# Gathering the second expert's rows by token number in an attention and two-stage expert kernel

## The diff under test

The rows of the second expert (number 1) are gathered from `x_dram` by token numbers, found with a second one-hot product, by two indirect DMAs of GpSimd behind the ten scatters. SyncE's load of these rows goes, and its loads of the second half of expert 1's weights are no longer parted by it. VectorE computes the largest count ahead of the first expert's token numbers and the gate's reciprocal behind the slots; tile counts and ends are computed inside the branch. The matmuls whose result nobody reads become 8 and 4. In the last attention blocks, where there is no turn of probabilities left, the values product is issued ahead of the turn of the block before.

```diff
@@ SyncE
-            sp.wait_ge(m["route_ready"], 4)
+            sp.wait_ge(m["route_ready"], 2)
...
-            stream(1, 1, W2S[:2])
+            stream(1, 1, W2S)
             sp.wait_ge(m["scattered"], 16 * RT)
             sp.wait_ge(m["slots_zeroed"], 16)
-            load_rows(expert_value(sp, off_of, 1, 0, N), "x_rows_loaded")
             sp.dma_start(pay[:, :, :], ...
-            stream(1, 1, W2S[2:])
@@ GpSimd, behind the scatters
+            pool.wait_ge(m["second_id_ready"], 1)
+            pool.wait_ge(m["xT_psum"], 2)
+            for g_ in range(TURNS):
+                pool.indirect_dma_start(x_rows[:, g_, :], None, x_dram[:, :],
+                                        bass.IndirectOffsetOnAxis(second_id[0:ROWS_T, g_:g_ + 1], 0)).then_inc(m["second_loaded"], 16)
@@ VectorE
-            dve.wait_ge(m["ex_done"], 1)
-            then(... c_["sum"] ...); then(... c_["eps"] ...); then(ve.reciprocal(x_nat[:, :, GATE], ...))
+            dve.wait_ge(m["count_ready"], 1)
+            then(ve.tensor_copy(e_["all"][:, :], half[2][:, 0:E1]))
+            ve.tensor_reduce(e_most[:, :], e_["all"][:, :], AX.X, ALU.max).then_inc(m["most_step"], 1)
+            dve.wait_ge(m["most_step"], 1)
+            ve.tensor_copy(most_of[:, :], e_most[:, :]).then_inc(m["most_ready"], 1)
             dve.wait_ge(m["token_psum"], 1)
...
+            then(ve.scalar_tensor_tensor(out=second_slot[:, :], in0=rank[:, :, 1], scalar=1.0, in1=onehot[:, :, 1],
+                                         op0=ALU.add, op1=ALU.mult))
+            for r in range(RT):
+                ve.tensor_scalar(in_first[:, r, :], slot_row[:, :], second_slot[:, r:r + 1], None,
+                                 ALU.is_equal).then_inc(m["second_ready"], 1)
+            dve.wait_ge(m["second_token_psum"], 1)
+            ve.tensor_reduce(second_token[0:ROWS_T, :], ...).then_inc(m["second_step"], 1)
+            dve.wait_ge(m["second_step"], 1)
+            ve.tensor_copy(second_id[0:ROWS_T, :], second_token[0:ROWS_T, :]).then_inc(m["second_id_ready"], 1)
@@ TensorE
-                if out_u is not None:
+                if out_u is not None and turn_u is not None:
                     turn_out(it, out_u)
                 if values_u is not None:
                     values(it, values_u)
+                if out_u is not None and turn_u is None:
+                    turn_out(it, out_u)
...
             pe.wait_ge(lo_done[0], 2)
-            keep_clock_wide(16)
+            keep_clock_wide(8)
+            tokens("second_ready", "second_token_psum")
...
-            for _ in range(8):
+            for _ in range(4):
                 te.matmul(bank[3][:, :], w_hi[0][:, 0:P], w_hi[0][:, 0:512], ...)
```

More of the change, by code:

```diff
@@ L77, in moe_chain_kernel @@
         slot_of = sb("slot_of", [P, RT], I32)
+        second_id = sb("second_id", [P, 2], I32)
         tiles_of = sb("tiles_of", [P, E1], I32)
@@ L128, in moe_chain_kernel @@
             first_slot = sb("first_slot", [P, RT], F32, a)
+            second_slot = sb("second_slot", [P, RT], F32, a)
             in_first = sb("in_first", [P, RT, TOK], BF16, a)
@@ L132, in moe_chain_kernel @@
             first_id = sb("first_id", [P, 2], I32, a)
+            second_token = sb("second_token", [P, 2], F32, a)
             x_first = sb("x_first", [ROWS_T, 2, DM], F32, a)
@@ L179, in moe_chain_kernel @@
             slots_zeroed wg_loaded r_step ex_done onehot_ready rank_ready route_ready scattered payload_in
-            x_stored partial_logits shift_ready counted count_ready first_ready token_psum first_step first_id_ready first_loaded
+            x_stored partial_logits shift_ready counted count_ready first_ready token_psum first_step first_id_ready first_loaded second_ready second_token_psum second_step second_id_ready second_loaded
             hi_done x_rows_loaded xT_psum xT_hi xT_lo h1_psum h1_right h1_sum h1_hi h1_lo x2_psum x2_sum x2_hi x2_lo
@@ L183, in moe_chain_kernel @@
             w1_hi w1_lo w2_hi w2_lo s_step x_summed t_step t_hi t_lo p2_loaded p2_step token_ready out_stored passed
-            pads_zeroed most_step most_ready first_again more_full more_w_hi more_w_lo
+            pads_zeroed most_step most_ready more_ready more_step first_again more_full more_w_hi more_w_lo
             more_x_rows_loaded more_xT_psum more_xT_hi more_xT_lo more_h1_psum more_h1_right more_h1_sum more_h1_hi more_h1_lo
@@ L456, in _ @@
             with any_more(sp):
+                sp.wait_ge(m["more_ready"], 2)
                 sp.wait_ge(m["scattered"], 16 * RT)
@@ L829, in _ @@
             act.reg_mov(K, 0)
-            act.wait_ge(m["route_ready"], 4)
             with any_more(act):
+                act.wait_ge(m["more_ready"], 2)
                 with act.Fori(0, E1) as e:
@@ L849, in _ @@
                 alone(act)
+            act.wait_ge(m["route_ready"], 2)
             x_hi(0)
@@ L1050, in _ @@
                                  ALU.is_equal).then_inc(m["first_ready"], 1)
-            dve.wait_ge(m["ex_done"], 1)
-            then(ve.tensor_reduce(c_["sum"][:, :], r_["ex"][:, :, :], AX.X, ALU.add))
-            then(ve.tensor_scalar(c_["eps"][:, :], c_["sum"][:, :], TINY, None, ALU.add))
-            then(ve.reciprocal(x_nat[:, :, GATE], c_["eps"][:, :]))
+            dve.wait_ge(m["count_ready"], 1)
[3 more added lines that the diff above has]
+            ve.tensor_copy(most_of[:, :], e_most[:, :]).then_inc(m["most_ready"], 1)
             dve.wait_ge(m["token_psum"], 1)
@@ L1060, in _ @@
             ve.tensor_copy(first_id[0:ROWS_T, :], first_token[0:ROWS_T, :]).then_inc(m["first_id_ready"], 1)
-            dve.wait_ge(m["count_ready"], 1)
-            then(ve.tensor_copy(e_["all"][:, :], half[2][:, 0:E1]))
             then(ve.tensor_tensor_scan(e_["incl"][:, :], e_["all"][:, :], e_zero[:, :], 0.0, ALU.add, ALU.add))
@@ L1067, in _ @@
             then(ve.tensor_reduce(c_["pos"][:, :], r_["val"][:, :, :], AX.X, ALU.add))
+            dve.wait_ge(m["ex_done"], 1)
+            then(ve.tensor_reduce(c_["sum"][:, :], r_["ex"][:, :, :], AX.X, ALU.add))
+            then(ve.tensor_scalar(c_["eps"][:, :], c_["sum"][:, :], TINY, None, ALU.add))
+            then(ve.reciprocal(x_nat[:, :, GATE], c_["eps"][:, :]))
             ve.tensor_copy(slot_of[:, :], c_["pos"][:, :]).then_inc(m["route_ready"], 1)
-            ve.tensor_reduce(e_most[:, :], e_["all"][:, :], AX.X, ALU.max).then_inc(m["most_step"], 1)
@@ L1070, in _ @@
             ve.tensor_copy(off_of[:, :], e_["base"][:, :]).then_inc(m["route_ready"], 1)
[L1071 to L1076, removed]
@@ L1077, in _ @@
-            then(ve.tensor_scalar(e_["tiles"][:, :], e_["more"][:, :], 1.0, None, ALU.add))
-            ve.tensor_copy(tiles_of[:, :], e_["tiles"][:, :]).then_inc(m["route_ready"], 1)
+            then(ve.scalar_tensor_tensor(out=second_slot[:, :], in0=rank[:, :, 1], scalar=1.0, in1=onehot[:, :, 1],
[3 more added lines that the diff above has]
+                                 ALU.is_equal).then_inc(m["second_ready"], 1)
@@ new lines, in _, with more_tiles @@
+            dve.wait_ge(m["second_token_psum"], 1)
+            ve.tensor_reduce(second_token[0:ROWS_T, :], half[3][0:ROWS_T, 0:2 * TURNS].rearrange("p (g v) -> p g v", v=2), AX.X,
+                             ALU.add).then_inc(m["second_step"], 1)
+            dve.wait_ge(m["second_step"], 1)
+            ve.tensor_copy(second_id[0:ROWS_T, :], second_token[0:ROWS_T, :]).then_inc(m["second_id_ready"], 1)
+            def more_tiles():
+                ve.tensor_copy(end_of[:, :], e_["incl"][:, :]).then_inc(m["more_ready"], 1)
+                ve.tensor_tensor(e_gt[:, :, :], e_["all"][:, :].unsqueeze(2).to_broadcast([P, E1, MAXT - 1]),
+                                 thresholds[:, :, :], ALU.is_gt).then_inc(m["more_step"], 1)
+                dve.wait_ge(m["more_step"], 1)
+                ve.tensor_reduce(e_["more"][:, :], e_gt[:, :, :], AX.X, ALU.add).then_inc(m["more_step"], 1)
+                dve.wait_ge(m["more_step"], 2)
+                ve.tensor_scalar(e_["tiles"][:, :], e_["more"][:, :], 1.0, None, ALU.add).then_inc(m["more_step"], 1)
+                dve.wait_ge(m["more_step"], 3)
+                ve.tensor_copy(tiles_of[:, :], e_["tiles"][:, :]).then_inc(m["more_ready"], 1)
@@ L1141, in _ @@
             dve.reg_mov(K, 0)
-            dve.wait_ge(m["route_ready"], 4)
             with any_more(dve):
+                more_tiles()
+                dve.wait_ge(m["more_ready"], 2)
                 with dve.Fori(0, E1) as e:
@@ L1177, in shares @@
                                  p2_inv[:, :].unsqueeze(2).to_broadcast([P, N // P, E2]), ALU.mult).then_inc(m["p2_step"], 1)
+            dve.wait_ge(m["route_ready"], 2)
             dve.sem_inc(m["h1_lo"], UP_BANKS)
@@ L1395, in _, with tokens @@
                       skip_group_check=True).then_inc(m["count_ready"], 1)
[L1396 to L1401, removed]
+            def tokens(ready, done):
+                for r in range(RT):
```

(16 more changed lines are left out.)

## The program it belongs to

```python
logits = x @ w_gate
expert_idx = np.argmax(logits, axis=1)
gate_w = probs[np.arange(N), expert_idx]
for e in range(E):                       # 8 experts
    mask = expert_idx == e
    xe = x[mask]
    h = np.maximum(xe @ w1[e], 0.0)
    ye = h @ w2[e]
    out[mask] = gate_w[mask, None] * ye
...
for e in range(E):                       # 4 experts, all tokens
    h = np.maximum(x @ w1[e], 0.0)
    out += p[:, e:e + 1] * (h @ w2[e])
```

## The kernel as it stood

| what | value |
|---|---|
| median of three runs | 689.32 us (688.4 to 690.61) |
| the profiled execution, its time and its span | 690.2 us, 688.3 us |
| mean granted TensorE clock | 0.985 |
| TensorE busy | 663.3 us (96%) |
| last attention normalisation on VectorE (L952) starts | 129.90 us |
| first tile: its turn of rows (L1415) starts, its first product (L1428) starts | 145.60 us, 147.73 us |
| second tile: SyncE issues its rows (L451), its turn starts | 156.03 us, 162.90 us |
| landing of that load, and of the later ones (median) | 6.7 us, 4.1 us |
| TensorE's wait for `h1T` between 150 and 203 us (its only listed one) | 0.9 us |
| period of one later tile (turn at 201.97 us, next at 220.84 us) | 18.87 us |

### One profiled run, no edit

How to read it: one execution, slowest core, us unless ns; L and a number is a source line. 1 busy time by engine, 2 the same in 40 slices (tenths; PEclk the granted TensorE clock), 3 DMA queues, 4 the chain that set the end, 5 groups by cost and what they waited for, 6 DMA issues and landing times.

```text
span 688.3 us, 12491 instructions
## 1 busy us (share of the span) xinstructions
PE 663.3 (96%) x4576; PEld 598.4 (87%) x4577; DVE 450.5 (65%) x1051; ACT 301.9 (44%) x704; POOL 294.0 (43%) x314
## 2 busy tenths in 40 slices
PE   5999999789999999999999999999999999999996
PEld 5777777679999999999889989988998899899885
DVE  3677777737888888759466556646655665566463
ACT  2788887235778776625133123313322331333120
POOL 4788878162221222134242453255235424532515
PEclk9899999889999999999999999999999999999998
DMA  6635506258777776621010110011011101110003
GB/s 209 233 104 190 181 22 204 101 172 259 244 249 252 227 237 219 212 65 31 30 34 29 62 62 31 31 62 62 15 48 62 36 27 61 62 32 1 1 0 138
DMA packets 30089, 73.97 MB, mean 107 GB/s; under 512 B 5584, under 2 KB 5584, under 8 KB 30032
## 3 DMA queue, kind: packets, MB, share of 16 engines
q1 hardware_dynamic: 28128, 66.84, 29.7%
q0 software_dynamic: 1584, 5.15, 2.0%
q10 hardware_dynamic: 320, 1.22, 0.5%
HBM read 65.64 MB, written 7.55 MB: 106 GB/s over the span
## 4 chain that ended last, share of the span: by engine, by line
PE 92%; POOL 2%; DVE 2%; DMA 1%; issue 1%; ACT 1%; SPq 0%; DVEq 0%; ACTq 0%
PE wide L1579 28%; PE bank L1549 17%; PE bank L1428 7%; PE wide L1442 6%; PE wide L1549 6%; PE bank L1365 4%; PE bank L1349 4%; PE wide L1317 3%; PE bank L1430 3%; PE wide L1444 3%; PE bank L1503 2%; PE bank L1332 2%; PE wide L1503 1%; PE bank L1291 1%; DMA stages<-in_moe_w 1%
## 5 line engine op out<-in xcount | busy, mean ns | idle before, releaser
L1269 DVE SCALAR_TENSOR_TENSOR acc<-wide,p,acc 128x512 f32<-128x512 f32 x135 | 101.4, 751 | 72.6 <-PE wide L1579 72.6
L578 POOL TENSOR_TENSOR bias<-cum_bc,cum_col 64x64 f32<-64x64 f32 (+4 forms) x80 | 60.9, 770 | 24.6 <-ACT probs L725 19.7
L653 POOL TENSOR_TENSOR wr1l<-stages,wr1h 128x1024 fp32r<-128x1024 f32 x8 | 19.2, 2400 | 103.4 <-ACT wr1h L802 103.4
L653 POOL TENSOR_TENSOR wr0l<-stages,wr0h 128x1024 fp32r<-128x1024 f32 x7 | 16.8, 2401 | 101.2 <-ACT wr0h L802 101.2
L965 DVE CUSTOM_DVE_ANT_0 bias<-wide,bias 64x64 f32<-64x64 f32 (+4 forms) x80 | 37.2, 485 | 31.6 <-PE wide L1322 20.7
L1579 PE MATMUL wide<-wr0h,hT0l 128*128 128x512 f32 x144 | 56.1, 390 | 0.0
L1579 PE MATMUL wide<-wr0h,hT0h 128*128 128x512 f32 x144 | 56.1, 389 | 0.0
L1579 PE MATMUL wide<-wr1h,hT1h 128*128 128x512 f32 x144 | 56.1, 389 | 0.0
L1579 PE MATMUL wide<-wr1h,hT1l 128*128 128x512 f32 x144 | 56.1, 389 | 0.0
L1579 PE MATMUL wide<-wr0l,hT0h 128*128 128x512 f32 x144 | 56.0, 389 | 0.0
L1579 PE MATMUL wide<-wr1l,hT1h 128*128 128x512 f32 x144 | 56.0, 389 | 0.0
(11 more groups left out here) (305 smaller groups left out, 2113.1 us busy)
## 6 DMA issues: line engine op xcount, KB each, us to landing
stages<-in_moe_w SPq DMA_DIRECT2D x96, 512.0 KB, 4.2
cum_bc<-cum_dram SPq DMA_DIRECT2D x6, 576.0 KB, 8.1
x_rows<-x_slots SPq DMA_DIRECT2D x7, 384.0 KB, 4.1
v_nat<-in_v SPq DMA_DIRECT2D x8, 320.0 KB, 3.0
q_raw<-in_q SPq DMA_DIRECT2D x8, 288.0 KB, 4.1
k_raw<-in_k SPq DMA_DIRECT2D x8, 288.0 KB, 4.7
cum_bc<-cum_dram ACTq DMA_DIRECT2D x2, 576.0 KB, 4.8
x_dram<-x_nat SPq DMA_DIRECT2D x1, 1024.0 KB, 5.7
```

The source lines that it names most:

```text
L578: g.tensor_tensor(bias[u % BIASES][0:R, 0:K], cum_bc[0:R, it % 2 * (4 * S) + (2 * pl + hh) * S:][:, 0:K], cum_col[0:R, i, it * 4 + (2 * pl ...
L653: g.tensor_tensor(wr[r % 2][1][:, W2AT:ROUND_W], stage[slot], wr[r % 2][0][:, W2AT:ROUND_W].bitcast(F32), ALU.subtract).then_inc(m["w2_lo" ...
L1269: ins = ve.scalar_tensor_tensor(out=acc[:, t, :], in0=y, scalar=p_, in1=acc[:, t, :], op0=ALU.mult, op1=ALU.add)
```

## Measured

The kernel needs nearly the same time, 0.21% less.

The changed kernel takes 687.98 us (median of 20 runs, 686.4 to 689.96), the kernel before 688.99 us (20 runs, 687.2 to 690.76). The ratio is 0.9979 with a 95% interval of 0.997 to 0.9987: about 1.45 us faster (0.0021 x 688.99), which is clear of noise; as a single figure it stays under 0.3%. The profiled executions have spans of 688.3 us before and 686.8 us after, with mean granted clocks of 0.985 and 0.977.

A forecast was written before the change was run, and what follows sets the result against it. TensorE was taken to be on nearly the whole chain, so only its earlier start or resumption pays: 3.3 us gained together, less about 1 us for the clock, leaves about 2.3 us; forecast 687.0 us, range 684.7 to 689.6.

The forecast's parts named there:

- faster by more than 0.3%: Whole kernel: outcome given a chance of 0.50, against 0.40 for within 0.3% and 0.10 for slower.
- Issuing the values product first: End of attention: the last values product, issued ahead of the turn, starts about 0.9 us sooner and takes the routing along.
- The first tile's turn: Ahead of the first tile: turn starts near 143.2 us instead of 145.6, some 2.4 us sooner, the 0.9 us included.
- The 1.37 us at the branch: Ahead of the first tile: TensorE's idle time at the branch before the change; new branch forecast near 142.0 us.
- TensorE's wait of 0.9 us for the second expert's weights: First tile: weight piece behind the row load lands in 7.32 us; without that load most of the wait should go.
- The clock: First tile: clock may return only inside it; 3 us of work at half clock cost 1.5 us, two in three, about 1 us.

## Review

### Why the prediction was right in direction and too large in size

The measured gain is 1.45 us (0.9979, 0.997 to 0.9987) where 2.3 us were forecast; 687.98 us lies in the range, but faster by more than 0.3%, the case given the largest chance, did not come.

**Main cause of the outcome.** The gain is that of issuing the last attention block's values product ahead of the turn of the block before. Alone it made the kernel before 0.19% faster (0.9981, 0.997 to 0.9993); with it taken out of the changed kernel nothing was gained (1.0004, 0.9994 to 1.0014). In the traces of all eight kernels the way from one fixed score product of attention to the first product of the routing takes 16.02 us with the old order and 15.25 or 15.26 us with the new. The rest of the change, the second expert's gather with its product, the fewer matmuls that nobody reads and the moved branch work, comes to nothing. In the profiled executions it wins 1.23 us between the routing's first thin product (the one-hot product that gives the first expert's token numbers) and the first tile's turn of rows, and 1.15 us between the second tile's turn and the third's, and loses 2.49 us between the first and the second turn, where the products of the first 4.7 us run at 0.50 of the clock.

**Issuing the values product first was forecast at 0.9 us.** The traces show 0.76 us once the 0.84 us by which the two executions already differed are taken off; right. The time of that step alone is 1.3 us with an interval down to 0.5 us, so whether it gives more than the traces show is open.

**The first tile's turn was forecast 1.5 us sooner besides.** It came 1.23 us sooner relative to the routing's first thin product; near enough. That it stood at 142.77 us, with 143.2 us forecast, is partly luck, since 0.84 us of it was there before the first changed line. The 1.37 us at the branch was taken over unchanged into that sum, and 1.35 us is what the changed kernel shows, but for another reason: the branch instruction went from 4.59 us to 0.36 us, and what stands bare now is the load of the largest count (0.70 us) behind the products, two short steps and the branch. A kernel that only cut the matmuls to 8 and 4, with the values product first, left 4.21 us bare and was 1.8 us slower than without the cut. So the sum came out right by luck, through a step that was not understood.

**TensorE's wait of 0.9 us for the second expert's weights (listed as one for `h1T`, near 166 us) was forecast to go.** It went, and the second tile's stretch fell by 1.15 us; right. Before, the chain leads from the wait to a weight piece that was issued behind SyncE's row load and took 7.32 us to land. With that load put back in the changed kernel a wait of 2.1 us for the same operand came back, behind a piece that took 5.84 us. In the three kernels with gathered rows no TensorE wait hangs on such a landing. The load does not bring the wait in each execution, though: with only the values product moved it stayed where it was, and no such wait is listed. There is also a second limit that the forecast did not have. With 16 instead of 8 matmuls that nobody reads ahead of the second one-hot product of the changed kernel, the first tile ran at full clock, and TensorE stood 0.92 us for `h1T` at its end, because VectorE needed 2.80 us for a weight piece that otherwise takes 1.2 us.

**The clock was the step that was mis-sized.** It was put at 1.5 us for 3 us of work at half clock, weighed at two in three, 1 us. In the profiled execution the clock stood at 0.50 from before the first tile's turn until 4.7 us behind its first product, and the stretch grew by 2.49 us. The sum had no term for the clock ahead of the tile either, where the second one-hot product took 2.01 us and the four matmuls behind it 2.08 us; at full clock, in the changed kernel with 16 instead of 8 matmuls ahead of them, they took 1.02 and 1.19 us. Over many runs: 58 runs of the kernel before have spans that fall by 0.23 us for each 0.001 of mean clock (correlation -0.76), and the changed kernel with the values product put back behind the turn had a mean clock 0.0078 lower than the kernel before beside it, which by that slope is 1.8 us. This is an estimate from a correlation, and the slope is not the same in each kernel: 0.16 us in the 20 runs of the changed kernel (correlation -0.73), and none in the 12 runs with the values product moved alone (-0.03). The loss and its cause are also seen the other way: in that kernel with 16 matmuls the clock was at 0.98 by 138 to 140 us, and from the routing's first thin product to the third tile's turn it took 47.49 us instead of 49.70 us. That kernel's time, though, was no better beyond doubt (0.998, 0.9965 to 0.9995, against 0.9979), with its mean clock at 0.9887 against 0.9839. That the clock takes back all that the routing wins is shown in single traces and not in the times: even the far ends of the two intervals (0.9965 and 0.9987) are 1.5 us apart, not 2.2 us. What the gathers alone are worth stays open too (with the second expert's rows loaded by SyncE instead, 0.9982, 0.9971 to 0.9993).

The Trainium skill, "TensorE: Matmul & The Clock Gate", section "Part 1: The HAM clock gate (the "warmup" mystery)", says that how many matmuls run at the lower clock varies from run to run of one kernel. This case shows such a variation in the mean clock and did not count matmuls: the changed kernel's mean clock lies between 0.977 and 0.989 over 20 runs, and its six runs at 0.98 or below take 687.84 to 689.96 us, its six at 0.988 and above 686.5 to 687.34 us.

### What to carry to other kernels

Matmuls that nobody reads may do two jobs, holding the clock and covering another delay of the queue; before cutting them, look at the branch and register rows of the queue under them and at the clock in the stage behind. Where a change has a small sure part and a large intricate one, run each alone: here three changed lines were the whole gain. And compare the stretches between fixed events, not the ends of two single executions, which differed by 0.84 us before the first changed instruction ran.

### What the runs showed of the hardware

A compare-and-branch on TensorE's queue, skipping the same unused code, took 4.59, 4.71, 4.42 and 3.68 us in the four kernels without a second one-hot product between the loop of wide matmuls and the branch, and 0.36 to 0.45 us in the four with it; on the other queues it took 45 to 67 ns throughout. In the kernel before, three packets of the instruction queues fall between 140 and 142 us, inside the branch (139.0 to 143.6 us); in the changed kernel such packets fall at 135, 136 and 139 us, ahead of the branch at 140.5 us, and one at 141 us. The Trainium skill, "Runtime: NRT & Kernel Launch", section "Instruction fetch mechanics", says that a taken branch whose target lies outside what was fetched forces a load of instructions before execution goes on. The rows agree with that, but no run took the load away by itself, and what started the early load in the changed kernel is not known.

VectorE's operation on one weight piece (128x1024) took 1.21 to 1.23 us where GpSimd had no piece in work and 1.28 to 1.32 us where it overlapped the last 0.2 us of GpSimd's own operation on a piece (2.39 us). In the three traces where it began 0.29, 0.53 and 0.67 us behind the start of GpSimd's it took 3.16, 2.95 and 2.80 us: each time it ended 1.08 or 1.09 us behind the end of GpSimd's, whenever it had begun. No run changed this overlap by itself.
